# Sums of weight blocks formed once in the first group and kept in DRAM, with the lows moved from GpSimd to VectorE

## The chip, the core and the metric

The kernel runs on one core of a Trainium2 chip. A core has TensorE (PE: matmuls, and PEld: the loads of their stationary operand), VectorE (DVE), ScalarE (ACT), GpSimd (POOL) and SyncE (SP, which here only starts transfers), and 16 DMA engines. PE, DVE, ACT and POOL each run their instructions in the order written; they meet through semaphores. Weights and intermediate rows live in DRAM, operands in SBUF, matmul results in eight PSUM banks. The metric is the device time of one launch in microseconds (us).

## The reference

Three stages run one after the other: a decayed linear attention, a gated feed-forward over 3072 tokens, and a layer of eight experts with one expert per token. The change lies in the second stage. Cut to what matters:

```python
def _moe_ref(x, w_a, w_b, w_out):        # x 3072x512; w_a, w_b 512x1536; w_out 1536x512
    a = x @ w_a
    b = x @ w_b
    return (a * b @ w_out)
...
    x = _moe_ref(x=x, **moe_kwargs)
    return _moe2_ref(x=x, **moe2_kwargs) # argmax gate over 8 experts, relu(x @ w1[e]) @ w2[e]
```

## The kernel before

**Number format.** Every float32 operand of a matmul is split into a rounded high part (made by ACT with a copy into the matmul's type) and the low rest (operand minus high, made by DVE or POOL). A product is then three matmuls: high by high, high by low, low by high.

**Stages.** Attention takes the span up to 78 us. The feed-forward treats six groups of 512 tokens. Group 0 (78 to 177 us) runs plainly: for each of the KF = 12 blocks f of 128 hidden units, 24 matmuls give x @ w_a and x @ w_b, DVE multiplies them (line 1363), ACT and DVE split the product g, and 12 matmuls of the block before add g @ w_out. Two passes follow: pass 0 takes groups 1 and 2 together, pass 1 groups 3 and 4. Then group 5 runs as group 0 did (584 to 691 us), and the experts take the rest. Between the passes, and behind the second one, TensorE works off the second group's product with w_out (`down2(0)` to `down2(11)`, line 1465, 12 matmuls each) and a few small products of the expert gate, among them `pe_yT`, `pe_partial`, `pe_logits` and `pe_rank`. The second of these stretches is called the transition below.

**A step of a pass.** For each f a pass forms the 2 by 2 block product of the weights [A11 A12; A21 A22] with two groups of tokens by a scheme of seven half-size products instead of eight. Its operands are the plain blocks A11, A12 and A22, the sums S1 = A21 + A22, S2 = S1 - A11, S3 = A11 - A21 and S4 = A12 - S2 (`ws_hi`, `ws_lo`; two sets, used in turn), and seven like sums of x (`xs_hi`, `xs_lo`, once per pass). Weights come with 512 KB per step in four transfers (`load_ws`) into one buffer `ws_raw`, two steps ahead. The seven products go into three PSUM banks in the order P1, P2, U2, P7, U4, C12, C22, six matmuls each (line 1436), with two halves of `down1` (line 1450) in between, so a step has 54 matmuls. `pe_pass` waits ahead of the last product for `c22_done`, because DVE still has to read bank 2:

```python
            product(n, bank[0], S4, B22, False)
            pe.wait_ge(c22_done, n + 1)
            product(n, bank[2], A22, T4, False)
```

**DVE in a pass** (`dve_pass`, order written by hand): the low of the last g1, then c11 (line 1300), three `dots`, c22 (line 1304, writes `g2_raw`), a dot, the product of the second gate (line 1308), a dot, c21 (1314), the product of the first gate (1317), the remaining dots. A dot (line 1273) multiplies 128 rows of y by one row of gate weights with the sum kept; 64 of these per pass do the expert gate of the group before, five or six in a step. Both of its inputs are in SBUF; those of lines 1300, 1304 and 1314 are one PSUM bank and one SBUF tile.

**POOL in a pass** (`ws_rest`, line 947): the four sums and the lows of the blocks, 512 + 256 + 1024 columns, for the step after; once the steps of a pass are through, the lows of the second group's gated product (`g2_lo`, line 977). **ACT** makes the highs and copies three partial results out of PSUM for DVE (`u_sb`, line 986, and others). **SP** starts every load, in the order of `sp_pass`, and stops at the waits written there.

**Around the second pass's end.** SP asks for w_a and w_b again, for group 5 (`load_wab`, 24 transfers of 256 KB, four for each pair of blocks f), stores y, and behind the wait for `down2_done` of turn 8 loads x of group 5. ACT and DVE split blocks 0 to 5 of these weights in the transition and blocks 6 to 11 in group 5 (`split_wab_hi`, `split_wab_lo`, line 388).

## Time and profile before

| | us |
|---|---|
| three timed runs | 1042.32, 1044.56, 1040.54; median 1042.32 |
| the profiled execution, its own time | 1039.91 |
| its span, first to last instruction | 1038.1 |
| busy PE / DVE / ACT / POOL in the span | 996.4 / 663.9 / 355.5 / 365.4 |
| mean granted TensorE clock, as a share of full speed | 0.995 |

1.8 us of the profiled execution lie outside the span. TensorE is busy for 96% of it, though that counts modelled ends of matmuls. The page cuts the span in 40 slices of 26 us and gives the busy share of each in tenths; the steps of the passes are slices 8 to 13 and 16 to 20, where POOL stands at 6 or 7 and DVE mostly at 8 or 9:

```
PE   8999998899999999999999799999999999999998
DVE  4554355698997669899945488767554636354542
POOL 5760003677667457666723000001211111221111
```

A matmul of 512 columns starts 0.227 us after the one before it when nothing is waited for (12.24 us for the 54 of a step); the mean of a group of matmuls shows their latency, not this pace. "[1.20 <-DVE g_raw L1304]" behind an instruction says that its engine was idle for 1.20 us ahead of it and what ended that.

### The profile page before, as it was taken

What the parts mean: (1) busy time and instruction counts of PE and PEld (TensorE: products, weight loads), DVE (VectorE), ACT (ScalarE), POOL (GpSimd) and SP (SyncE); (2) the same over time, 40 slices, a digit from 0 to 9 for tenths busy, and PEclk for the clock granted to TensorE, in tenths of its full rate; (3) what the DMA queues carried; (4) which work ended last, traced back from release to release, by engine and by line L of the source; (5) the groups of instructions that cost most, each with busy time, mean ns of one, the idle gap of its engine ahead of it and who ended that gap; (6) DMA issues with size and microseconds to landing.
All of it is one profiled execution on the core that took longest, in us unless ns stands there. A gap on an engine that the chain in (4) does not pass through costs nothing.

```text
span 1038.1 us, 17311 instructions
## 1 busy us (share of the span) xinstructions
PE 996.4 (96%) x5662; PEld 814.1 (78%) x5663; DVE 663.9 (64%) x1165; ACT 355.5 (34%) x597; POOL 365.4 (35%) x296
## 2 busy tenths in 40 slices
PE   8999998899999999999999799999999999999998
PEld 6888887677778777777788687788888888888886
DVE  4554355698997669899945488767554636354542
ACT  2544343333333523333333323131433424233431
POOL 5760003677667457666723000001211111221111
PEclk9999999999999999999999899999999999999999
DMA  9998830322211522222139443121744334344311
GB/s 363 377 343 292 212 81 19 93 72 71 72 55 48 156 55 63 81 73 66 36 83 220 113 143 98 35 61 32 295 154 164 121 119 143 102 163 169 118 36 37
DMA packets 86328, 130.69 MB, mean 126 GB/s; under 512 B 10485, under 2 KB 58037, under 8 KB 85632
## 3 DMA queue, kind: packets, MB, share of 16 engines
q1 hardware_dynamic: 81488, 115.99, 37.1%
q0 software_dynamic: 4480, 13.91, 4.0%
q8 instruction: 29, 0.48, 0.2%
q14 instruction: 27, 0.22, 0.1%
q10 hardware_dynamic: 304, 0.09, 0.0%
HBM read 112.10 MB, written 18.66 MB: 126 GB/s over the span
## 4 chain that ended last, share of the span: by engine, by line
PE 65%; DVE 20%; issue 8%; ACT 3%; DMA 2%; SPq 1%; POOL 1%; ACTq 0%; DVEq 0%; POOLq 0%
PE bank L1866 15%; PE bank L1890 14%; DVE products L1273 11%; PE bank L1416 8%; PE bank L1436 8%; PE bank L1465 4%; PE bank L1540 4%; PE bank L1450 3%; PE bank L1874 2%; PE bank L601 2%; PE bank L631 2%; DVE c_sb L1300 1%; DVE g_raw L1304 1%; PE bank L722 1%; DVE probs L559 1%
## 5 line engine op out<-in xcount | busy, mean ns | idle before, releaser
L1273 DVE SCALAR_TENSOR_TENSOR products<-y_sb,gate_row 128x512 f32<-128x512 f32 x192 | 196.6, 1024 | 13.3 <-ACT y_sb L1057 4.8
L1866 PE MATMUL bank<-w,xe 128*128 (+1 forms) x648 | 158.9, 399 | 0.2 <-issue 0.2
L1436 PE MATMUL bank<-xs_hi,ws_hi 128*128 128x512 f32 x336 | 133.4, 397 | 20.4 <-DVE g_raw L1304 15.1
L1866 PEld LDWEIGHTS bank<-w,xe 128*128 128x128 f32 x648 | 119.4, 188 | 27.8 <-issue 1.5
L1436 PE MATMUL bank<-xs_hi,ws_lo 128*128 128x512 f32 x336 | 130.9, 390 | 0.0
L1436 PE MATMUL bank<-xs_lo,ws_hi 128*128 128x512 f32 x336 | 130.9, 389 | 0.0
L1811 POOL DMA_INDIRECT out<-ye,idx_scatter x26 | 26.9, 1034 | 240.7 <-DVE ye L1769 232.7
L1436 PEld LDWEIGHTS bank<-xs_hi,ws_hi 128*128 128x128 f32 x336 | 63.0, 188 | 42.8 <-DVE g_raw L1304 23.3
L1806 POOL DMA_INDIRECT xg<-x_rows,idx_gather x28 | 35.2, 1255 | 147.8 <-DMA x_rows<-t_scale 95.7
L1890 PE MATMUL bank<-w_hi,hT_hi 128*128 (+1 forms) x208 | 83.7, 402 | 0.2 <-issue 0.2
L1890 PE MATMUL bank<-w_hi,hT_lo 128*128 (+1 forms) x208 | 81.3, 391 | 0.0
L1890 PE MATMUL bank<-w_lo,hT_hi 128*128 (+1 forms) x208 | 81.1, 390 | 0.0
L1595 DVE TENSOR_TENSOR hT_lo<-bank,hT_hi 128x512 fp32r<-128x512 f32 x52 | 33.6, 685 | 72.6 <-ACT hT_hi L1735 72.6
L1416 PE MATMUL bank<-x_hi,wab_hi 128*128 128x512 f32 x192 | 75.1, 391 | 0.2 <-issue 0.2
L1416 PE MATMUL bank<-x_lo,wab_hi 128*128 128x512 f32 x192 | 74.8, 390 | 0.0
L1416 PE MATMUL bank<-x_hi,wab_lo 128*128 128x512 f32 x192 | 74.7, 389 | 0.0
L1436 PEld LDWEIGHTS bank<-xs_hi,ws_lo 128*128 128x128 f32 x336 | 63.1, 188 | 13.4
L953 POOL TENSOR_TENSOR ws_sum<-ws_raw 128x256 f32<-128x256 f32 x24 | 18.8, 782 | 155.4 <-PE bank L1416 82.1
L1436 PEld LDWEIGHTS bank<-xs_lo,ws_hi 128*128 128x128 f32 x336 | 63.1, 188 | 12.3
L966 POOL TENSOR_TENSOR ws_lo<-ws_sum,ws_hi 128x1024 fp32r<-128x1024 f32 x24 | 61.6, 2568 | 12.6 <-ACT ws_hi L944 10.4
L1735 ACT CAST hT_hi<-bank 128x512 fp32r<-128x512 f32 x52 | 28.0, 589 | 104.3 <-PE bank L1874 102.3
L1728 ACT ACTIVATE h_sb<-bank 128x512 f32<-128x512 f32 x54 | 31.5, 596 | 90.9 <-PE bank L1866 90.9
(234 smaller groups left out, 2024.5 us busy)
## 6 DMA issues: line engine op xcount, KB each, us to landing
raw<-in_w SPq DMA_DIRECT2D x64, 512.0 KB, 5.9
rows<-in_steps SPq DMA_DIRECT2D x20, 768.0 KB, 7.7
wab_raw<-in_weights SPq DMA_DIRECT2D x48, 256.0 KB, 9.3
gate_row<-xT_dram SPq DMA_DIRECT2D x48, 256.0 KB, 3.9
ws_raw<-in_weights SPq DMA_DIRECT2D x96, 128.0 KB, 2.9
rows<-in_steps SPq DMA_DIRECT2D x24, 256.0 KB, 8.6
x_rows<-y_sb SPq DMA_DIRECT2D x6, 1024.0 KB, 8.6
xT_dram<-x_all SPq DMA_DIRECT2D x5, 1024.0 KB, 12.7
```

Source lines behind the costliest of these rows:

```text
L966: nc.gpsimd.tensor_tensor(low[:, S1:S4 + 1], to[:, S1:S4 + 1], high[:, S1:S4 + 1].bitcast(F32), ALU.subtract).then_inc(ws_lo_done, 1)
L1273: nc.vector.scalar_tensor_tensor(products, y_sb[:, t], 1.0, gate_row[e % GATE_SLOTS], ALU.mult, ALU.mult, accum_out=L3[:, t, e:e + 1]).the ...
L1416: ins = nc.tensor.matmul(to, wab(w, f, j), x[s][:, k, :], start=(k == 0 and m == 0), stop=(k == KD - 1 and m == 2))
L1436: ins = nc.tensor.matmul(to, w[n % 2][:, a, k], x[:, b, k], start=(opens and k == 0 and m == 0), stop=(k == 1 and m == 2), skip_group_chec ...
L1450: ins = nc.tensor.matmul(bank[4 + t], gp[:, n % 2, toks], wo(w, f), start=(f == 0 and m == 0), stop=(f == KF - 1 and m == 2))
L1465: ins = nc.tensor.matmul(bank[t], gp[:, toks], wo(w, f), start=(f == 0 and m == 0), stop=(f == KF - 1 and m == 2))
L1540: ins = nc.tensor.matmul(bank[4 + t], gp[:, f % 2, toks], wo(w, f), start=(f == 0 and m == 0), stop=(f == KF - 1 and m == 2))
L1595: nc.vector.tensor_tensor(low[:, 4 * o:4 * o + 4].rearrange("p k t -> p (k t)"), bank[2 + o], high[:, 4 * o:4 * o + 4].rearrange("p k t -> ...
L1728: nc.scalar.activation(h_sb[:, o * 512:(o + 1) * 512], bank[o], ACT.Relu).then_inc(h_read, 1)
L1806: nc.gpsimd.indirect_dma_start(out=xg_first[s] if i < FIRST else xg[s], out_offset=None, in_=x_rows[0:rows_there], in_offset=bass.Indirect ...
L1866: ins = nc.tensor.matmul(bank[o], x[:, s, k, :], w[:, bass.ds(half + (k * FE + o * 512), 512)], start=(k == 0 and m == 0), stop=(k == KD - ...
L1890: ins = nc.tensor.matmul(bank[5 + s], h[:, k, :], w[:, bass.ds(half + k * DM, DM)], start=(k == 0 and m == 0), stop=(k == KE - 1 and m == 2))
```

## The change

- **Sums once.** The sums S1 to S4 of blocks f = 2 to 11 are formed in group 0 by DVE from the weights that lie there (`kept_sums`, four subtracts or adds of 128x256), split by ACT (`kept_high`) and DVE (`kept_low`, 128x1024 each), and stored by a transfer that POOL starts (`pool_ff`), 1 MB per block, into `s_kept` in DRAM. Both passes load high and low of the next step's block from there (`load_kept`, two transfers of 512 KB on SP's queue, one step ahead).
- **Fresh sums.** For f = 0 and 1 of each pass DVE forms sums and lows in the pass itself (`ws_sums`, `ws_sums_low`).
- **Lows of the plain blocks** (512 + 256 columns) go from POOL to DVE in every step (`ws_low`), between c11 and the dots. POOL keeps the subtract of `g2_lo` and the starting of the stores.
- **The end of pass 1.** SP loads the weights of two of the six pairs of blocks, stores y, loads x of group 5 behind `down2_done` of turn 4 instead of 8, and then the four other pairs. All splits of these weights are made in the transition; group 5 has none. ACT makes the highs of `g2` 10 and 11 ahead of x's split.
- **Small products between the passes** move two or three `down2` later: `pe_partial` from behind `down2(4)` to behind `down2(5)`, `pe_logits` behind `down2(7)`, `pe_rank` behind `down2(10)`.

The semaphores of DVE's gate results are merged into one, `gated`. The diff, cut to its core:

```diff
+FRESH = 2
+KEPT = KF - FRESH
...
+    s_kept = nc.dram_tensor("s_kept", (KEPT, P, 2, 4 * 2 * P), F32, kind="Internal").ap()
...
-    XS_MIX_AT = {7: (0, 1), 8: (2, 3)}
+    XS_MIX_AT = {6: (0,), 7: (1,), 8: (2, 3)}
...
     def load_ws(sp, n):
...
+            sp.wait_ge(ws_lo_done, 2 * n)
...
+    def load_kept(sp, n):
+
+        if n % KF >= FRESH:
+            if n < KF:
+                sp.wait_ge(s_out, 16 * (n - FRESH + 1))
+            ws_set_free(sp, n)
+            for h, to in enumerate((ws_hi, ws_lo)):
+                sp.dma_start(to[n % 2][:, S1:S4 + 1].bitcast(F32).rearrange("p a k t -> p (a k t)"), s_kept[n % KF - FRESH][:, h]).then_inc(s_in[n % 2], 16)
...
-            for q in range(HALVES):
+            for q in range(2):
                 load_wab(sp, q)
         store_y(sp, first)
+        if p + 1 == len(PASSES):
+            sp.wait_ge(down2_done, p * TURNS + 4)
+            load_x(sp, GROUPS - 1, 1)
+            for q in range(2, HALVES):
+                load_wab(sp, q)
         store_scale(sp, first - 1)
-        if p + 1 == len(PASSES):
-            sp.wait_ge(down2_done, p * TURNS + 8)
-            load_x(sp, GROUPS - 1, 1)
...
+    def four_sums(dve, to, parts, mixed, base):
+
+        a11, a12, a21, a22 = parts
+        v = nc.vector
+        v.tensor_tensor(to[0], a21, a22, ALU.add).then_inc(mixed, 1)
+        v.tensor_tensor(to[2], a11, a21, ALU.subtract).then_inc(mixed, 1)
+        dve.wait_ge(mixed, base + 1)
+        v.tensor_tensor(to[1], to[0], a11, ALU.subtract).then_inc(mixed, 1)
+        dve.wait_ge(mixed, base + 3)
+        v.tensor_tensor(to[3], a12, to[1], ALU.subtract).then_inc(mixed, 1)
...
+    def ws_low(dve, n):
+
+        high, low = ws_hi[n % 2], ws_lo[n % 2]
+        dve.wait_ge(ws_hi_done, 2 * n + 2)
+        nc.vector.tensor_tensor(low[:, A11:A12 + 1], ws_raw[:, 0:2], high[:, A11:A12 + 1].bitcast(F32),
...
+    def kept_sums(dve, f):
+
+        j = f - FRESH
+        dve.wait_ge(wab_in[f // 2], 4 * 16)
+        if j >= 3:
+            dve.wait_ge(s_out, 16 * (j - 2))
...
     def pool_ff(pool):
-        ws_rest(pool, 0)
+        for j in range(KEPT):
+            pool.wait_ge(s_lo_done, j + 1)
+            if j:
+                pool.wait_ge(s_out, 16 * j)
+            pool.dma_start(s_kept[j], s_both[j % 3].bitcast(F32).rearrange("p h a k t -> p h (a k t)")).then_inc(s_out, 16)
...
         else:
-            for f in range(6, 9):
+            act.wait_ge(product_done, PRODUCTS * KF * (p + 1))
+            for f in range(6, 10):
                 for q in range(2 * f - 12, 2 * f - 10):
-                    act.wait_ge(product_done, PRODUCTS * KF * (p + 1))
                     split_wab_hi(act, q, 1)
                 g2_high((f,))
-            g2_high((9,))
-        act_exp(act, first)
-        g2_high((10,))
-        if p + 1 == len(PASSES):
-            act.wait_ge(down2_done, p * TURNS + 4)
+            act_exp(act, first)
+            g2_high((10, 11))
+            act.wait_ge(down2_done, p * TURNS + 8)
             split_x_hi(act, 1, 1)
-        g2_high((11,))
+            for q in range(8, KF):
+                split_wab_hi(act, q, 1)
...
                 if first and f + 2 < KF:
+                    kept_sums(dve, f + 2)
                     split_w_lo(dve, f + 2)
+                if first and FRESH <= f + 1 < KF:
+                    kept_low(dve, f + 1)
...
-            pe.wait_ge(ws_lo_done, 3 * (n + 1))
+            pe.wait_ge(ws_lo_done, 2 * (n + 1))
+            if f < FRESH:
+                pe.wait_ge(s_lo_done, sums_before(n) + 1)
+            else:
+                pe.wait_ge(s_in[n % 2], 32 * (kept_before(n) // 2 + 1))
...
         pe_yT(pe, first)
-        down2(3)
-        down2(4)
+        for f in range(3, 6):
+            down2(f)
         pe_partial(pe, first, yT_pass)
-        down2(5)
+        for f in range(6, 8):
+            down2(f)
         pe_logits(pe, first, part_pass)
-        for f in range(6, 9):
+        for f in range(8, 11):
             down2(f)
         pe_rank(pe, first)
-        for f in range(9, KF):
+        for f in range(11, KF):
             down2(f)
```

DVE's order in the third step of the first pass (f = 2), from c11 (c_sb) to c21; `products,L_61` is a dot, g_raw is `g2_raw`. Before:

```order
L1300 TENSOR_TENSOR c_sb<-bank,p_sb 128x512
L1273 SCALAR_TENSOR_TENSOR products,L_61<-y_sb,gate_row_137 128x512
L1273 SCALAR_TENSOR_TENSOR products,L_61<-y_sb,gate_row_138 128x512 x2
L1304 TENSOR_TENSOR g_raw<-bank,u_sb 128x512
L1273 SCALAR_TENSOR_TENSOR products,L_61<-y_sb,gate_row_138 128x512
L1308 TENSOR_TENSOR g_raw<-bank,g_raw 128x512
L1273 SCALAR_TENSOR_TENSOR products,L_61<-y_sb,gate_row_138 128x512
L1314 TENSOR_TENSOR g_sb<-bank,u_sb 128x512
```

and with the change:

```order
L1372 TENSOR_TENSOR c_sb<-bank,p_sb 128x512
L1001 TENSOR_TENSOR ws_lo_126<-ws_raw,ws_hi_124 128x512
L1003 TENSOR_TENSOR ws_lo_126<-ws_raw,ws_hi_124 128x256
L1343 SCALAR_TENSOR_TENSOR products,L_61<-y_sb,gate_row_143 128x512
L1343 SCALAR_TENSOR_TENSOR products,L_61<-y_sb,gate_row_144 128x512 x2
L1378 TENSOR_TENSOR g_raw<-bank,u_sb 128x512
L1343 SCALAR_TENSOR_TENSOR products,L_61<-y_sb,gate_row_144 128x512
L1382 TENSOR_TENSOR g_raw<-bank,g_raw 128x512
L1343 SCALAR_TENSOR_TENSOR products,L_61<-y_sb,gate_row_144 128x512
L1388 TENSOR_TENSOR g_sb<-bank,u_sb 128x512
```

Two lows of the next step's weights, 512 and 256 columns, now stand between c11 and the three dots, ahead of the sum (g_raw<-bank,u_sb) that TensorE's last product waits for.

DVE's order at the end of the first step of the first pass (f = 0), where no dots remain. Before:

```order
L1273 SCALAR_TENSOR_TENSOR products,L_61<-y_sb,gate_row_135 128x512
L1308 TENSOR_TENSOR g_raw<-bank,g_raw 128x512
L1314 TENSOR_TENSOR g_sb<-bank,u_sb 128x512
L1317 TENSOR_TENSOR g_sb<-c_sb,g_sb 128x512
L1289 TENSOR_TENSOR g_lo<-g_sb,g_hi 128x512
```

and with the change:

```order
L1343 SCALAR_TENSOR_TENSOR products,L_61<-y_sb,gate_row_141 128x512
L1382 TENSOR_TENSOR g_raw<-bank,g_raw 128x512
L1388 TENSOR_TENSOR g_sb<-bank,u_sb 128x512
L1391 TENSOR_TENSOR g_sb<-c_sb,g_sb 128x512
L1009 TENSOR_TENSOR ws_lo_126<-ws_sum_128,ws_hi_124 128x1024
L1359 TENSOR_TENSOR g_lo<-g_sb,g_hi 128x512
```

A low of 128x1024, that of the sums formed afresh for the second step, now stands behind the product of the first gate, the last of DVE's work in that step; TensorE's second step begins behind it (`s_lo_done`).

SP's order behind the last step of the second pass. Before:

```order
L805 DMA gate_row_138<-xT_dram 128x512
L365 DMA wab_raw<-in_weights 64x4x256 x24
L824 DMA x_rows<-y_sb 128x4x512
L798 DMA x_rows<-t_scale 128x4x1
L356 DMA x_raw<-xT_dram 128x4x128 x4
L805 DMA gate_row_135<-xT_dram 128x512
```

and with the change:

```order
L849 DMA ws_hi_124<-s_kept 128x1024
L849 DMA ws_lo_126<-s_kept 128x1024
L377 DMA wab_raw<-in_weights 64x4x256 x8
L853 DMA x_rows<-y_sb 128x4x512
L368 DMA x_raw<-xT_dram 128x4x128 x4
L377 DMA wab_raw<-in_weights 64x4x256 x16
L812 DMA x_rows<-t_scale 128x4x1
L819 DMA gate_row_141<-xT_dram 128x512
```

The four loads of x moved ahead of sixteen of the twenty-four weight loads, and the store of t_scale went behind them all.

## Rows read from the trace of the kernel before

**Rows 1.** TensorE's waits, whole span: us in total, times, longest.

```profile
PE bank L1436 <- DVE g_raw L1304: 15.1, 18, 2.6
PE bank L1465 <- POOL g_lo L977: 5.8, 1, 5.8
PE bank L1436 <- issue: 3.2, 1, 3.2
PE bank L1247 <- DVE part_first L1251: 2.4, 1, 2.4
...
PE bank L1113 <- DVE yT_pass L1279: 1.0, 1, 1.0
PE bank L1119 <- DVE part_pass L1124: 1.0, 1, 1.0
```

**Rows 2.** Chain that ended last: start us, us, what.

```profile
326.44 6.80 PE bank L1436 x30
...
548.51 5.46 PE bank L1465 x24
...
578.72 5.49 PE bank L1465 x12
```

**Rows 3.** Timeline, 213 to 218 us: start, us, engine, line, operation.

```profile
213.72 0.59 ACT L986 COPY u_sb<-bank 128x512 f32<-128x512 f32 x1 [1.18 <-PE bank L1436]
...
213.76 2.62 POOL L966 TENSOR_TENSOR ws_lo<-ws_sum,ws_hi 128x1024 fp32r<-128x1024 f32 x1 [0.18 <-POOL ws_lo L962]
...
214.17 2.76 DVE L1273 SCALAR_TENSOR_TENSOR products<-y_sb,gate_row 128x512 f32<-128x512 f32 x1
...
216.01 0.39 PE L1436 MATMUL bank<-xs_hi,ws_lo 128*128 128x512 f32 x1
...
216.87 0.68 DVE L1304 TENSOR_TENSOR g_raw<-bank,u_sb 128x512 f32<-128x512 f32 x1
...
217.60 0.50 PE L1436 MATMUL bank<-xs_hi,ws_hi 128*128 128x512 f32 x1 [1.20 <-DVE g_raw L1304]
```

**Rows 4.** Stretches: window, length, busy us by engine, clock, DMA share, GB/s.

```profile
183.70:337.00 153.30, 143.85 (x622) 115.58 (x623) 130.81 (x216) 50.76 (x87) 106.10 (x84) 1.00 0.26 69
...
535.00:584.00 49.00, 43.23 (x196) 34.65 (x195) 24.00 (x55) 18.97 (x32) 15.48 (x11) 0.94 0.92 194
```

**Rows 5.** Groups of VectorE, first pass: busy us, mean ns, idle before.

```profile
L1273 DVE SCALAR_TENSOR_TENSOR products<-y_sb,gate_row 128x512 f32<-128x512 f32 x64 | 76.3, 1192 | 6.2 <-ACT y_sb L1057 4.8
...
L1304 DVE TENSOR_TENSOR g_raw<-bank,u_sb 128x512 f32<-128x512 f32 x12 | 8.2, 684 | 2.7 <-ACT u_sb L986 2.7
```

**Rows 6.** Groups of VectorE, group 5.

```profile
L1273 DVE SCALAR_TENSOR_TENSOR products<-y_sb,gate_row 128x512 f32<-128x512 f32 x62 | 42.9, 691 | 3.6 <-ACT y_sb L1049 1.2
...
L388 DVE TENSOR_TENSOR wab_lo<-wab_raw,wab_hi 128x1024 fp32r<-128x1024 f32 x6 | 7.4, 1226 | 1.5 <-ACT wab_hi L375 1.5
```

**Rows 7.** Groups of VectorE, group 0.

```profile
L1363 DVE TENSOR_TENSOR g_sb<-bank,b_sb 128x512 f32<-128x512 f32 x12 | 8.3, 692 | 32.9 <-PE bank L1416 32.9
```

**Rows 8.** Groups over the whole span, one of VectorE.

```profile
L572 DVE TENSOR_TENSOR states<-state_dec,bank 128x256 f32<-128x256 f32 x16 | 6.7, 416 | 9.2 <-ACT state_dec L518 9.2
```

**Rows 9.** Timeline, the way into the first pass.

```profile
177.74 2.34 POOL L966 TENSOR_TENSOR ws_lo<-ws_sum,ws_hi 128x1024 fp32r<-128x1024 f32 x1 [0.18 <-POOL ws_lo L962]
...
180.18 0.47 PE L1436 MATMUL bank<-xs_hi,ws_hi 128*128 128x512 f32 x1 [3.24 <-issue]
```

**Rows 10.** DMA issues: tensor, count, KB each, median us from issue to landing.

```profile
x_rows<-y_sb SPq DMA_DIRECT2D x6, 1024.0 KB, 8.6
xT_dram<-x_all SPq DMA_DIRECT2D x5, 1024.0 KB, 12.7
```

**Rows 11.** Timeline, the way out of the second pass.

```profile
574.40 2.18 ACT L890 CAST x_hi<-x_raw 128x512 fp32r<-128x512 f32 x4 [12.08 <-DMA x_raw<-xT_dram]
...
577.18 1.49 POOL L977 TENSOR_TENSOR g_lo<-g_raw,g_hi_ring 128x512 fp32r<-128x512 f32 x1 [12.84 <-ACT g_hi_ring L1001]
```

**Rows 12.** A stretch while weights are loaded again, columns as in rows 4.

```profile
540.00:562.00 22.00, 22.00 (x113) 17.63 (x112) 10.80 (x23) 11.80 (x18) 9.44 (x8) 1.00 1.13 229
```

More of the change, by code:

```diff
@@ L230, in build, with g2_at @@
     ws_sum = [place(f"ws_sum{i}", (P, PRODUCTS, 2, P), where=w_lo_at + sets_at + i * half_bytes) for i in range(2)]
+    s_at = (x1_at, x1_at + 2 * 8 * P * 4, small_at + 8 * P * 4 * 2)
+    s_sum = [place(f"s_sum{r}", (P, 4, 2, P), where=a + 8 * P * 4) for r, a in enumerate(s_at)]
+    s_both = [place(f"s_both{r}", (P, 2, 4, 2, P), F32R, where=a) for r, a in enumerate(s_at)]
+    def g2_at(p, f):
+        return (f + 4) % 8 if p and f < 8 else f
     def g2_hi(f):
@@ new lines, in ws_sums @@
+    def ws_sums(dve, n):
+        if n % KF < FRESH:
+            dve.wait_ge(ws_in, 64 * (n + 1))
+            ws_set_free(dve, n)
+            four_sums(dve, [ws_sum[n % 2][:, S1 + j] for j in range(4)], [ws_raw[:, j] for j in range(4)], s_mixed, 4 * sums_before(n))
+    def ws_low(dve, n):
+        high, low = ws_hi[n % 2], ws_lo[n % 2]
+        dve.wait_ge(ws_hi_done, 2 * n + 2)
+        nc.vector.tensor_tensor(low[:, A11:A12 + 1], ws_raw[:, 0:2], high[:, A11:A12 + 1].bitcast(F32),
+                                ALU.subtract).then_inc(ws_lo_done, 1)
+        nc.vector.tensor_tensor(low[:, A22], ws_raw[:, 3], high[:, A22].bitcast(F32), ALU.subtract).then_inc(ws_lo_done, 1)
@@ new lines, in ws_sums_low @@
+    def ws_sums_low(dve, n):
+        if n % KF < FRESH:
+            high, low = ws_hi[n % 2], ws_lo[n % 2]
+            dve.wait_ge(s_hi_done, sums_before(n) + 1)
+            nc.vector.tensor_tensor(low[:, S1:S4 + 1], ws_sum[n % 2][:, S1:S4 + 1], high[:, S1:S4 + 1].bitcast(F32),
+                                    ALU.subtract).then_inc(s_lo_done, 1)
+    def kept_sums(dve, f):
[3 more added lines that the diff above has]
+            dve.wait_ge(s_out, 16 * (j - 2))
+        cols = slice((f % 2) * P, (f % 2 + 1) * P)
+        four_sums(dve, [s_sum[j % 3][:, i] for i in range(4)], [wab_raw[:, f // 2, 2 * i:2 * i + 2, cols] for i in range(4)],
+                  s_mixed, 4 * j)
+        dve.wait_ge(s_mixed, 4 * j + 4)
@@ L1072, in group @@
                     xs_high(act, 0, XS_HI_AT[f])
+                if first and f == KF - 2:
+                    ws_high(act, 0, 0)
+                    ws_high(act, 0, 1)
                 if not first:
-                    if f + RELOADED < KF:
-                        act.wait_ge(down2_done, len(PASSES) * TURNS)
-                        split_wab_hi(act, f + RELOADED, 1)
                     if f in AT_W1_HI:
@@ L1083, in group @@
             if first:
-                for part in range(3):
-                    ws_high(act, 0, part)
+                ws_high(act, 0, 2)
             else:
@@ L1329, in dve_pass @@
         else:
-            for q in range(2):
+            for q in range(3):
                 split_wab_lo(dve, q, 1)
@@ L1335, in dve_pass @@
         else:
-            for q in range(2, 4):
+            for q in range(3, 5):
                 split_wab_lo(dve, q, 1)
@@ L1343, in dve_pass @@
         else:
-            for q in range(4, RELOADED):
+            for q in range(5, 7):
                 split_wab_lo(dve, q, 1)
@@ L1347, in dve_pass @@
         if p + 1 == len(PASSES):
+            split_wab_lo(dve, 7, 1)
             split_x_lo(dve, 1, 1)
         dve_scale(dve, first, link)
+        if p + 1 == len(PASSES):
+            for q in range(8, KF):
+                split_wab_lo(dve, q, 1)
         assert count[0] == LINKS, count
@@ L1367, in group @@
                 if first and f + 2 < KF:
+                    kept_sums(dve, f + 2)
                     split_w_lo(dve, f + 2)
+                if first and FRESH <= f + 1 < KF:
+                    kept_low(dve, f + 1)
                 if first and f == 0:
@@ L1375, in group @@
                     xs_low(dve, 0, XS_LO_AT[f])
+                if first and f == KF - 2:
+                    ws_sums(dve, 0)
+                    ws_low(dve, 0)
+                if first and f == KF - 1:
+                    ws_sums_low(dve, 0)
                 if not first:
-                    if f + RELOADED < KF:
-                        split_wab_lo(dve, f + RELOADED, 1)
                     known = TILES - TG
```

133 lines of the change are left out of this document (70 added, 63 removed).

## The prediction

> **What bounds the kernel now.** I read TensorE's waits first, then the chain that ended last, then single steps. TensorE loses little in few places: 15.1 us in 18 waits for the sum that line 1304 makes (c22), 5.8 at one place behind the second pass, 3.2 at the way into the first pass, 2.4 in group 5, and two of 1.0 between the passes [rows 1]. In the chain, 30 matmuls of a step take 6.80 us, so 0.227 each and 12.24 for a step's 54; 24 matmuls of `down2` take 5.46, but the last 12 alone take 5.49 [rows 2], at a lower clock: the stretch around them was granted 0.94 on the mean [rows 4].
>
> Why c22 comes late shows in the third step [rows 3]. The third dot starts at 214.17 and takes 2.76 us, although ScalarE's copy that c22 needs is done at 214.31. GpSimd's 128x1024 low starts at 213.76 and ends at 216.38; the dot ends half a us behind it. c22 itself, which reads one PSUM bank and one SBUF tile, takes its usual 0.68. All dots of the pass show it: 64 take 1192 ns on the mean beside a GpSimd that is busy for 106.10 of 153.30 us [rows 4, 5]; in group 5, where GpSimd has next to nothing to do, 62 of the same shape take 691 ns [rows 6]; c22 is at 684 ns beside a busy GpSimd [rows 5]. So a VectorE operation with both inputs in SBUF and GpSimd's work hold each other up, and it is GpSimd's sums and lows that make c22 late.
>
> **The steps of the passes.** The idle time counts from the modelled end of a matmul, 0.39 after its start, while the next could start after 0.227: in rows 3 the starts lie 1.59 apart, so 1.36 are lost where 1.20 are shown, 0.16 more. The 18 waits cost 15.1 + 18 x 0.16 = 18.0 us. The longest, 2.6, falls where dots wait for copies of y (VectorE waits 4.8 us for those [rows 5]); of this one I let only 1.1 go. The other 17 cost 12.5 + 2.7 = 15.2.
>
> Do they go? VectorE gets two lows of 512 and 256 columns ahead of the dots, which I take at 0.69 + 0.42 = 1.11 us (rows 6 for 512, rows 8 for 256), and loses GpSimd as neighbour. From the end of c11 at some 211.8 (two dots of 1.19 [rows 5] back from the third one's start at 214.17 [rows 3]) the order is 1.11 of lows, three dots of 0.74 with their hand-over, and 0.68 of c22: 211.8 + 1.11 + 2.22 + 0.68 = 215.8. TensorE can take the last product at 216.01 + 0.23 = 216.24 [rows 3]. So it is in time by 0.4 us, and by some more since c11's own start was pushed back by a dragged low. The waits go as long as a dot takes under some 0.87 us; the row for a dot without GpSimd says 0.69. VectorE's work in a step with 5.3 dots is then 5.3 x 0.74 + 7 operations of 0.69 + 0.42 = 9.2 of 12.24 us, so it doesn't become the bound. Gain: 15.2 + 1.1 = **16.3**.
>
> **What the fresh sums cost.** In the second step of each pass the first product waits for the 128x1024 low of the sums, which stands behind the last gate product of the step before, and that step has no `down1` to cover it. Behind the last matmul come its tail and hand-overs, 0.3 (0.16 of tail, and 0.05 from c22's end to the next matmul in rows 3, twice), c21 at 0.68, the product at 0.69 and the low at 1.23 [rows 5, 6]: 2.9 us, twice: **-5.8**. Before, GpSimd had the low done by then. Bounds: -5 without any pause between the operations, -9 if a dragged low takes 2.76 as the dot in rows 3.
>
> **The way into the first pass.** The 3.24 us that TensorE stands there [rows 9] end as GpSimd's low of the first step's sums ends, 177.74 + 2.34; this chain goes, +3.4 with the 0.16. In its place VectorE works more in group 0. It had 32.9 us of idle time there [rows 7]; it gets ten blocks of four 128x256 sums at 0.42 [rows 8] and a low of 1.23 [rows 6], 2.9 each, and 4.0 for the first step's weights (1.7, 0.69 + 0.42, 1.23): 33. Nothing is left on the whole, and the sums and lows of x fall on the last blocks. In block 8 it has the gate's product and low (1.38), 1.7 of sums, two weight lows (1.23 + 0.69), the kept low (1.23) and two blocks of x sums (2.46): 8.7, and with hand-overs some 9.2 against 8.16 for TensorE's 36 matmuls. Blocks 9 and 10 are like it, so the last gate product comes 2.8 to 3.7 us late. Together **-0.5**, bounds -2.5 and +1.5.
>
> **Stores and loads of the kept sums.** A store of 1 MB per block of 8.16 us, one after another, and VectorE waits for the third before: some 9.8 us of cover. Writing 1 MB took 8.6 us from issue to landing in the median at one place and 12.7 at another [rows 10]; the one of 12.7 lies in the attention, where weights come in beside it, so I take 8.6 and the cost as nothing. A load of 1 MB per step is asked for a step ahead, 12.24 us; by the same rows it is hidden by 3.6 us or late by half a us. I take nothing; late in 20 steps it would be -10.
>
> **Between the passes.** The small products now stand two or three `down2` later, each 2.73 us of cover; the waits for yT_pass and part_pass, 1.0 each [rows 1], go: 2 x (1.0 + 0.16) = **+2.3**.
>
> **Behind the second pass and in group 5.** Before, x came last: ScalarE waits 12.08 us for its load, splits it until 576.6, then makes the high of the last g2, GpSimd its low until 578.67, and TensorE starts at 578.72 [rows 11]. That costs 5.8 + 0.16, and the next 12 matmuls 5.49 where the pace is 2.73: 8.7 in all. With the change x comes ahead of two thirds of the weights; but ScalarE now splits weights ahead of the highs of g2 that `down2(8)` and `down2(9)` need. With 2 MB of weights, 1 MB of y, 1 MB of x at the 229 GB/s of this stretch [rows 12], the third pair of blocks is there some 23 us behind the pass's end and the fourth at 28, plus about 2 us to be seen. Two splits of 1.1 and a high of 0.55 on ScalarE (by its 2.18 for four times 512 columns) and GpSimd's 1.49 [rows 11] follow: `down2(8)` at some 30, where TensorE comes at 26, and `down2(9)` about 2 late again; 0.8 more at x's low. New waits 6.5, at a clock that I assume stays up. Gain 8.7 - 6.5 = 2.2. In group 5 VectorE no longer makes six lows of 1226 ns [rows 6], 7.4 us, ahead of its chain to `part_first`; TensorE's wait of 2.4 for that [rows 1] goes, +2.6. Together **+4.8**, bounds -2 (waits of 10, the clock falling again) and +10 (no new wait).
>
> **The sum.** 16.3 - 5.8 - 0.5 + 2.3 + 4.8 = 17.1 us, against the profiled execution's own 1039.9: 1022.8. That execution lies 2.4 below the median of the three runs and 0.6 below their lowest, so I put the new median half way, at **1024**.
>
> **Rivals.** *The weights behind x are the new wait.* If the pairs land 3 us later each than I take, as 9 or 10 us from issue to landing in a full queue would make them, `down2(8)` to `down2(10)` wait 12 to 14 us in all and the clock falls as it did behind the 5.8 us wait [rows 2, 4]: 1030 to 1035. For it speaks that the stretch's DMA is full (1.13 in rows 12). *The end comes out better*, with all weights in time: 1015 to 1018; that needs over 229 GB/s, which nothing in this stretch shows.
>
> *Stores that hold up group 0 (slower).* Place: VectorE's wait ahead of the sums of blocks 3 to 9 of the kept ten. From 9.8 us per store on it is late, and beyond 8.16 each block adds the rest, since the stores go one after another. At 12.7 [rows 10] this is 2.9 + 6 x 4.5 = 30 us: 1053. It takes the gain away at about 11 us. Against it: the row of 8.6 is the nearer one, since those stores of y stand in the feed-forward too. By rows, each store has room to start: VectorE is idle for some 1.5 us right behind a kept low in the blocks up to 7 (8.16 less 1.38 + 1.7 + 1.92 + 1.23 and half a us of hand-overs), and only those stores are waited for by VectorE. The Trainium skill, page "SBUF — State Buffer", section "SBUF: two separate sides", speaks for this rival: a transfer that GpSimd starts needs descriptors that GpSimd writes, and it can't write them while VectorE holds the port pair that they share, so the transfer seems blocked until VectorE's operation is over. If by that rule a store moved only while VectorE stands and waits, seven times 8.6 less 1.5 us would be added: 50, some 1074; no row here shows a GpSimd store beside a full VectorE.
>
> *Dots stay slow (slower).* If it isn't GpSimd that drags them but, say, the addresses in the passes, operations with two SBUF inputs keep some 1.2 us. VectorE's step is then 5.3 x 1.24 + 4 x 0.68 + 4 x 1.05 = 13.5 of 12.24 us, 24 x 1.3 = 31 lost where 18 are lost now, the other terms +0.8: 1052. Against it stand the half us in rows 3 and the 691 ns in rows 6, from the same line.
>
> **How the numbers follow.** Forecast, 1018 to 1029: 0.60. Weights behind x: 0.14. Better end: 0.08. Kept loads late, 1030 to 1036: 0.06. Stores: 0.07, part of it near no change. Dots slow: 0.05. The range of 8 in 10 takes the first three and cuts their far ends: 1015 to 1034. A run of this kernel can be told from no change by about 0.5%, 5 us; faster than that: 0.86, within: 0.06, slower: 0.08.
>
> **What would show it.** In the profile after: line 1343 (the dots) near 0.69 to 0.75 us in the passes, and TensorE's waits for g_raw down to one or two; two waits of about 2.9 us for VectorE's ws_lo (line 1009), at the second steps; no TensorE wait for the loads of s_kept; TensorE's waits for GpSimd's g_lo at the ninth and tenth `down2`; no wait for part_first above 1 us; group 0 ending within 3 us of before. Dots above 0.9 us, or waits for the stores in VectorE's rows, would make the prediction wrong.

## The result

The changed kernel takes 1034.6 us in the median (1032.8 to 1037.5) against 1042.3 before: a ratio of 0.9931, 95% interval 0.9918 to 0.9944. The gain is 7.7 us where 18 were forecast, and the time lies just above the range. The profiled execution took 1033.3 us with a span of 1031.5; the table compares it with the profiled execution of the kernel before, whose span was 6.6 us longer.

Where the time went is read from the first matmul of each stage in the two timelines (group 0's, the first pass's, the first `down2`, and so on). The table gives the stretch from one such start to the next, in us.

| stretch | before | after | difference | forecast |
|---|---|---|---|---|
| attention | 78.6 | 78.7 | +0.1 | 0 |
| group 0, to the first product | 101.6 | 112.2 | +10.6 | +0.5 |
| first pass | 158.3 | 151.1 | -7.3 | -10.5 for both |
| between the passes | 42.4 | 42.6 | +0.2 | -2.3 |
| second pass | 154.8 | 148.8 | -6.1 | (above) |
| behind it, to group 5 | 48.3 | 48.2 | -0.1 | -2.2 |
| group 5 and the experts | 454.1 | 450.0 | -4.1 | -2.6 |

The passes and group 5 gave more than forecast, 17.5 us together; group 0 took 10.6 back, and the two stretches of `down2` gave nothing.

TensorE's longest waits after, over the whole span (us in total, times, longest), to be read beside [rows 1]:

```profile
PE bank L1631 <- DVE g_lo L1445: 9.3, 3, 4.1
PE bank L1522 <- issue: 5.5, 2, 2.8
PE bank L1551 <- POOL g_lo L1042: 4.9, 2, 2.5
PE bank L1536 <- DVE g_lo L1359: 2.7, 2, 2.0
PE bank L1522 <- DVE g_raw L1378: 1.8, 1, 1.8
```

The 18 waits for c22 have become one. The dots, which answer to [rows 5], in the first pass:

```profile
L1343 DVE SCALAR_TENSOR_TENSOR products<-y_sb,gate_row 128x512 f32<-128x512 f32 x64 | 44.0, 687 | 5.0 <-ACT y_sb L1126 3.6
```

687 ns instead of 1192, as in [rows 6]. The wait for part_first is gone too. The first row is new in its size: 9.3 us for the low of the gated product, 8.1 of them in group 0, where the kernel before has no such wait, and 1.3 in group 5. What VectorE itself waits for in group 0 (before, it waited 32.9 us for TensorE there [rows 7] and for no transfer):

```profile
DVE xs_raw L946 <- DMA xs_raw<-xT_dram: 8.4, 1, 8.4
...
DVE s_sum L984 <- DMA s_kept<-s_both: 5.2, 2, 3.0
```

And the timeline there: VectorE stands 8.43 us at the first sum of x, ahead of the gate's product of block 7, and so TensorE stands ahead of `down` of block 7; later the last gate's product comes late as well.

```profile
147.94 1.22 DVE L946 TENSOR_TENSOR xs_raw<-xs_raw 128x1024 f32<-128x1024 f32 x1 [8.43 <-DMA xs_raw<-xT_dram]
149.08 0.68 DVE L1443 TENSOR_TENSOR g_sb<-bank,b_sb 128x512 f32<-128x512 f32 x1
...
183.48 0.68 DVE L1443 TENSOR_TENSOR g_sb<-bank,b_sb 128x512 f32<-128x512 f32 x1
```

```profile
185.60 0.80 PE L1631 MATMUL bank<-wo_hi,g_hi 128*128 128x512 f32 x1 [4.03 <-DVE g_lo L1445]
```

Each of these waits costs more than itself. Stretches of group 0 and, last, of the one behind the second pass (window, length, then busy us and instruction counts of PE, PEld, DVE, ACT, POOL, then TensorE's granted clock, the DMA share, GB/s):

```profile
100.00:120.00 20.00, 20.00 (x89) 16.54 (x89) 12.94 (x22) 9.27 (x14) 1.10 (x2) 1.00 1.06 330
...
152.00:158.00 6.00, 6.00 (x16) 4.70 (x16) 5.27 (x7) 1.94 (x4) 0.53 (x1) 0.55 0.19 79
181.00:191.00 10.00, 5.97 (x16) 4.44 (x15) 8.66 (x16) 2.19 (x3) 0.00 (x0) 0.69 0.25 79
536.00:581.00 45.00, 39.37 (x181) 31.13 (x180) 17.84 (x36) 21.61 (x33) 15.17 (x11) 0.96 0.88 197
```

Behind the first wait the granted clock is 0.55, near the lower level of 1.2 GHz, for 6 us, and 0.69 around the second. So group 0's account is two waits of 4.2, counted from start to start; 0.7 for the slow first matmul behind each; some 2.7 for 6 us at 0.55; and some 2 for the last 12 matmuls. Less the 3.4 of [rows 9], which did go, that is 10.4 of the 10.6. In the first row, at 100 to 120 us, the DMA engines are full (share 1.06). They were so before, too (1.05), but now they move 330 GB/s for 275: the stores come on top of a full load, and something must come later.

### The profile page after: what moved, and what is told of

Read it like the earlier page. It is cut to its first block, busy times and chain, and to the rows that moved or that the text cites. A ratio compares the mean times of both kernels' runs of the same rounds, so it can differ in the third digit from the quotient of the medians.

```text
span 1031.5 us, 17289 instructions
## 1 busy us (share of the span) xinstructions
PE 996.3 (97%) x5662; PEld 818.5 (79%) x5663; DVE 641.3 (62%) x1283; ACT 344.7 (33%) x587; POOL 155.3 (15%) x138
## 3 DMA queue, kind: packets, MB, share of 16 engines
q1 hardware_dynamic: 87248, 136.97, 42.9%
## 4 chain that ended last, share of the span: by engine, by line
PE 80%; DMA 7%; DVE 6%; SPq 4%; issue 2%; ACT 1%; POOL 1%; DVEq 0%; ACTq 0%; POOLq 0%
PE bank L1522 22%; PE bank L1957 15%; PE bank L1981 14%; PE bank L1536 6%; PE bank L1502 5%; PE bank L1551 4%; PE bank L1631 4%; PE bank L1965 2%; DMA xT_dram<-x_all 2%; DMA rows<-in_steps 2%; SPq L377 2%; PE bank L643 1%; PE bank L613 1%; PE bank L736 1%; DMA xT_dram<-gates_T 1%
## 5 line engine op out<-in xcount | busy, mean ns | idle before, releaser
L1343 DVE SCALAR_TENSOR_TENSOR products<-y_sb,gate_row 128x512 f32<-128x512 f32 x192 | 132.1, 688 | 9.2 <-ACT y_sb L1126 3.6
L748 DVE CAST xe<-bank 128x512 fp32r<-128x512 f32 x27 | 18.6, 689 | 64.0 <-PE bank L736 64.0
L1052 ACT COPY u_sb<-bank 128x512 f32<-128x512 f32 x48 | 28.2, 587 | 81.1 <-PE bank L1522 81.1
```

Of the source, the lines that this page charges most:

```text
L1052: nc.scalar.copy(to, bank[0]).then_inc(snap_read, 1)
L1343: nc.vector.scalar_tensor_tensor(products, y_sb[:, t], 1.0, gate_row[e % GATE_SLOTS], ALU.mult, ALU.mult, accum_out=L3[:, t, e:e + 1]).the ...
```

## The experiments

Three theories of group 0. A: the stores of the kept sums slow the loads that stand ahead of x on SP's queue, and VectorE waits for x. B: VectorE's own new work, as much as its whole idle time, is too much. C: the order on the queue, not the traffic, makes x late. The table shows the stretches of all runs, in us, each from one profile. Stretches that an edit doesn't touch differ by up to 1.7, so less than 2 us isn't read from one profile. The 1.7 is TensorE's clock: behind the same waits of 1.98 and 2.76 us it was granted 0.50 in e1_xs_first (343.7 to 347 and 395 to 398 us), and 1.00 in the changed kernel. The kernel before was timed again beside each set of runs, at 1042.0 to 1044.6 us, so totals are best compared by their ratio to it. Runs without a ratio were executed once, and only their stretches are used.

| | group 0 | pass | between | pass | to group 5 | rest |
|---|---|---|---|---|---|---|
| after | 112.2 | 151.1 | 42.6 | 148.8 | 48.2 | 450.0 |
| e1_xs_first | 107.2 | 150.9 | 44.2 | 150.3 | 48.1 | 450.0 |
| e2_no_store | 101.8 | 150.8 | 44.2 | 150.3 | 47.7 | 473.8 |
| e3_low_early | 112.0 | 148.8 | 40.3 | 146.2 | 46.6 | 450.1 |
| e4_gpsimd_busy | 111.5 | 165.1 | 42.6 | 150.3 | 48.3 | 449.9 |
| e5_third_pair | 112.4 | 150.8 | 44.3 | 150.2 | 43.9 | 450.1 |
| e7_all | 107.2 | 148.8 | 40.3 | 146.2 | 45.7 | 450.0 |
| e8_four_fresh | 101.8 | 148.8 | 40.3 | 146.2 | 42.9 | 450.1 |
| e9_six_fresh | 101.0 | 148.9 | 40.3 | 146.3 | 45.7 | 450.1 |
| e10_ten_fresh | 100.3 | 149.7 | 40.3 | 146.2 | 44.5 | 449.9 |
| e11_act_queue | 104.6 | 149.2 | 40.3 | 146.2 | 44.5 | 450.5 |

**x ahead of the gate rows (e1_xs_first).**

```diff
+                for h in range(2):
+                    sp.wait_ge(a_done, 2 * h + 2)
+                    load_xs(sp, 0, h)
                 store_gates_T(sp)
                 load_gate_rows(sp, 0, range(GATE_SLOTS))
-                for h in range(2):
-                    sp.wait_ge(a_done, 2 * h + 2)
-                    load_xs(sp, 0, h)
```

> The loads of x for the first pass (xs_raw) go ahead of the gate's stores and rows on SP's queue, some 15 us earlier. Theory A: in the changed kernel group 0 is 10.6 us longer because VectorE waits 8.4 us for xs_raw, which the stores of the kept sums delay; then that wait is gone here, group 0 (first matmul of it to first product of the pass, 112.2 us now) falls to 102 to 105 and the time by 7 to 10 us, to some 1025. Rival B: VectorE's own new work in group 0 (33 us, as much as its idle time) is the cause and the wait for xs_raw only stands where it shows; then group 0 stays at 109 to 112 and the time within 3 us.

1029.7 us, ratio to before 0.9858 (0.9842 to 0.9875). The wait for xs_raw is gone and group 0 is 5.0 us shorter, but not at the 102 to 105 that theory A wanted. VectorE now waits longer for the stores themselves, and TensorE once, at the end of the group:

```profile
DVE s_sum L984 <- DMA s_kept<-s_both: 8.8, 3, 5.6
```

```profile
PE bank L1631 <- DVE g_lo L1445: 5.6, 1, 5.6
```

**Stores cut (e2_no_store).**

```diff
-                sp.dma_start(..., s_kept[n % KF - FRESH][:, h]).then_inc(s_in[n % 2], 16)
+                sp.dma_start(..., s_kept[0][:, h]).then_inc(s_in[n % 2], 16)
...
+            wide = 4 * 2 * P if j == 0 else 16
-            pool.dma_start(s_kept[j], ...)
+            pool.dma_start(s_kept[j][:, :, 0:wide], ...[:, :, 0:wide]).then_inc(s_out, 16)
```

> Nine of the ten stores of kept sums are cut to a 64th of their size and both passes load the first kept block ten times, so the sums used are not the right ones; every wait and operation stays. Theory A: without the stores' traffic the loads ahead of xs_raw run as before the change, xs_raw lands at about 136 to 138 us instead of 148, VectorE's wait for it shrinks to under 1 us, and group 0 falls to 102 to 105 us, as with the earlier loads. Rival B: group 0 stays at 109 to 112. Rival C (the queue order, not the traffic, made the loads late): xs_raw lands at 146 or later here as well.

With every VectorE operation in place and SP's order untouched, group 0 is 101.8 us: all but 0.3 us of the loss is gone, and VectorE's wait for x is 1.09:

```profile
138.54 1.23 DVE L946 TENSOR_TENSOR xs_raw<-xs_raw 128x1024 f32<-128x1024 f32 x1 [1.09 <-DMA xs_raw<-xT_dram]
```

That speaks against B and C: it is the stores' traffic. But theory A is only half of it. With x early (e1_xs_first) group 0 is still 5.4 us longer than here, by VectorE's waits for the stores themselves. (The total of 1049 says nothing, since the wrong sums change which experts are chosen: the first product of the experts takes 696 matmuls instead of 648, and the rest grew to 473.8.) The transfers asked for between 96 and 122 us show how x comes late. In the changed kernel (KB each, median us from issue to landing):

```profile
s_kept<-s_both POOLq DMA_DIRECT2D x3, 1024.0 KB, 10.3
wab_raw<-in_weights SPq DMA_DIRECT2D x10, 256.0 KB, 14.0
```

and in the kernel before, between 96 and 131 us:

```profile
q1 hardware_dynamic: 6628, 9.00, 91.3%
...
wab_raw<-in_weights SPq DMA_DIRECT2D x10, 256.0 KB, 11.6
```

SP's queue already filled 91% of the engines' time there. A megabyte more per block pushed back the weights, which took 2.4 us longer to land (12.7 in e2_no_store, where one store keeps its size), then the gate rows behind them, then x, asked for at 124.6 before, 132.2 after and 127.4 in e2_no_store (the timelines' rows on SP's queue).

The wait has a second condition: the change has VectorE form the first sum of x in block 6, the kernel before in block 7. VectorE was there at 139.5; a block of 8.16 us later it would have come at some 147.7, by this estimate, with the last of x there at 147.9. Leaving that sum in block 7 was not tried.

**The queue of the stores (e11_act_queue)**, with the four edits of e7_all below.

```diff
     def pool_ff(pool):
-        for j in range(KEPT):
-            pool.wait_ge(s_lo_done, j + 1)
...
+                if first and f >= FRESH:
+                    j = f - FRESH
+                    act.wait_ge(s_lo_done, j + 1)
...
+                    act.dma_start(s_kept[j], ...).then_inc(s_out, 16)
```

> The four edits with all ten stores of two fresh blocks, but started from ScalarE's queue at about the same places instead of GpSimd's. If the early stores take 10 to 11 us because GpSimd cannot write their descriptors beside VectorE, they land in 5 to 7 us here, VectorE's waits for them (9.4 us) go and group 0 falls from 107.2 to 102 or 103. If the traffic of the weights is what slows them, they take 9 to 11 us here too and group 0 stays at 106 or more.

Group 0 is 104.6 us, between the two expectations, and VectorE's waits for stores fall from 9.4 to 6.2 us. The stores asked for from 96 to 122 us and from 150 to 180 us, first from GpSimd (e7_all), then from ScalarE:

```profile
s_kept<-s_both POOLq DMA_DIRECT2D x3, 1024.0 KB, 10.6
```

```profile
s_kept<-s_both POOLq DMA_DIRECT2D x4, 1024.0 KB, 4.1
```

```profile
s_kept<-s_both ACTq DMA_DIRECT2D x3, 1024.0 KB, 9.9
```

```profile
s_kept<-s_both ACTq DMA_DIRECT2D x3, 1024.0 KB, 4.2
```

Early stores, while the DMA engines are full (1.06 in both), take some 10 us from either queue; late ones, beside a VectorE that is busy for 27.2 of 30 us in both kernels, take 4.1 and 4.2. So it is the other traffic that makes the early stores slow, and not the queue that they start from. The Trainium skill, page "SBUF — State Buffer", section "SBUF: two separate sides", says that a transfer started by GpSimd seems blocked while VectorE holds the port pair that the two share. No such block shows in these rows; whether VectorE's operations here hold that pair was not tried. From ScalarE's queue the first three stores took 0.6, 0.7 and 1.2 us less, 2.5 of the 2.6 us by which the group is shorter. That is one profile of each, and its cause was not told apart.

**The low of the fresh sums (e3_low_early)**: `ws_sums_low(dve, n + 1)` goes from behind the first gate's product to behind c22.

```diff
             v.tensor_tensor(g2_raw[:, g2_at(p, f)], bank[2], u4_sb, ALU.add).then_inc(gated, 1)
+            if n + 1 < STEPS_DONE:
+                ws_sums_low(dve, n + 1)
             dots(dve, g, cuts[0], cuts[1])
...
-            if n + 1 < STEPS_DONE:
-                ws_sums_low(dve, n + 1)
             dots(dve, g, cuts[2], d1)
```

> The 128x1024 low of the fresh sums goes from behind the first gate's product to right behind c22 in the step before. If the two waits of 2.9 us at the second steps are the low's place in VectorE's order, both go, and the time falls by 5 to 6 us, to 1028 or 1029. Rival: the copies of y, which hold up VectorE in that first step, are what ends last; then the first of them stays and about 3 us are gained.

1026.6 us, ratio 0.9835 (0.9818 to 0.9853). That is 8.2 us less than the changed kernel by the two spans and some 10 by the ratios, more than expected. In the changed kernel the second step stands as the prediction had it, c21, product, low, TensorE:

```profile
203.98 0.69 DVE L1388 TENSOR_TENSOR g_sb<-bank,u_sb 128x512 f32<-128x512 f32 x1 [0.54 <-PE bank L1522]
...
204.77 0.69 DVE L1391 TENSOR_TENSOR g_sb<-c_sb,g_sb 128x512 f32<-128x512 f32 x1
205.38 1.22 DVE L1009 TENSOR_TENSOR ws_lo<-ws_sum,ws_hi 128x1024 fp32r<-128x1024 f32 x1
...
206.70 0.47 PE L1522 MATMUL bank<-xs_hi,ws_hi 128*128 128x512 f32 x1 [2.76 <-issue]
```

Without it the passes are 2.3 and 2.6 us shorter (4.9 for the 5.8 summed), and the stretch between them 2.3 as well, which no theory had. The changed kernel shows why, at the end of the first pass:

```profile
342.19 1.22 DVE L1009 TENSOR_TENSOR ws_lo<-ws_sum,ws_hi 128x1024 fp32r<-128x1024 f32 x1
...
343.62 1.29 POOL L1042 TENSOR_TENSOR g_lo<-g_raw,g_hi_first 128x512 fp32r<-128x512 f32 x1 [4.45 <-ACT g_hi_first L1067]
...
343.95 0.98 DVE L1268 TENSOR_SCALAR g<-g 128x4 f32<-128x4 f32 x1
...
344.87 3.02 POOL L1042 TENSOR_TENSOR g_lo<-g_raw,g_hi_ring 128x512 fp32r<-128x512 f32 x2
...
345.18 0.97 DVE L1270 TENSOR_TENSOR t_scale<-g,g 128x4 f32<-128x4 f32 x1
346.07 0.68 DVE L1359 TENSOR_TENSOR g_lo<-g_sb,g_hi 128x512 fp32r<-128x512 f32 x1
...
346.80 0.50 PE L1536 MATMUL bank<-wo_hi,g_hi 128*128 128x512 f32 x1 [1.98 <-DVE g_lo L1359]
```

The low for the second pass's first step (342.19), then small steps of the gate, two of which take 0.97 and 0.98 beside a GpSimd at work on g2's lows, stand ahead of the low of the last first gate (346.07) that `down1` needs. In the kernel before, the same two steps run just ahead of GpSimd's lows, which start at 340.19 there:

```profile
339.70 0.17 DVE L1198 TENSOR_SCALAR g<-g 128x4 f32<-128x4 f32 x1 [0.35 <-ACT g L1098]
...
340.12 0.16 DVE L1200 TENSOR_TENSOR t_scale<-g,g 128x4 f32<-128x4 f32 x1
```

So the low of 1.22 us costs twice: by itself, and by pushing these steps into GpSimd's work. In e3_low_early, without it, they begin ahead of GpSimd's start at 341.70 and take 0.17 and 0.16 again, and the wait of 1.98 is gone.

**GpSimd busy again (e4_gpsimd_busy).**

```diff
+        for f in range(1, KF):
+            pool.wait_ge(product_done, PRODUCTS * f)
...
+            for k in range(11):
...
+                nc.gpsimd.tensor_tensor(idle_sb[2 + c % 2], idle_sb[0], idle_sb[1], ALU.add).then_inc(pad_done, 1)
```

> GpSimd gets eleven 128x256 adds of idle data in each of the steps 2 to 12 of the first pass, some 8.6 us per step, on tiles that nothing else uses; the second pass has none. If GpSimd's work is what drags VectorE's operations with two SBUF inputs, the dots (line 1343) of the first pass go from 0.69 to 1.1 or 1.2 us and TensorE's waits for c22 come back there, 1 to 2 us in each of 11 steps, so the pass is 10 to 22 us longer; the dots of the second pass stay at 0.69. If the dots were slow for another reason, both passes stay as they are.

The first pass is 14 us longer. The dots of the first pass and of the second, in the same execution:

```profile
L1355 DVE SCALAR_TENSOR_TENSOR products<-y_sb,gate_row 128x512 f32<-128x512 f32 x60 | 57.8, 964 | 1.2
```

```profile
L1355 DVE SCALAR_TENSOR_TENSOR products<-y_sb,gate_row 128x512 f32<-128x512 f32 x64 | 44.0, 688 | 1.4
```

and TensorE's waits in the first pass:

```profile
PE bank L1534 <- DVE g_raw L1390: 8.2, 10, 1.8
```

c22 itself, with one input in PSUM, isn't dragged in that pass:

```profile
L1390 DVE TENSOR_TENSOR g_raw<-bank,u_sb 128x512 f32<-128x512 f32 x11 | 7.5, 681 | 0.0
```

That is the reason given for the main gain, shown both ways: GpSimd's work on tiles that nobody shares drags the dots by 40% and brings the waits for c22 back; without it they go. The dots stay under the 1.1 expected; the adds here are of 256 columns and end sooner than the 128x1024 low of [rows 3], which was not tried apart.

**The third pair of weights (e5_third_pair)**: `range(2)` becomes `range(3)` ahead of the store of y, and `range(2, HALVES)` behind x `range(3, HALVES)`.

> Only SP's order behind the second pass changes: the third pair of weight blocks is asked for ahead of the store of y instead of behind x. If the transition's gain was lost because SP stands at its waits for y and for down2 while the DMA engines run dry, so that ScalarE waits 10.7 us for the third pair, the pair lands by 550 us of the trace instead of 561, TensorE's first wait for GpSimd's g_lo (2.5 us) goes and the second shrinks, and the stretch from the pass's last product to group 5 falls from 49.6 to 44 to 46 us. Rival (the DMA engines' rate is the limit): the fourth pair, or x, is later by as much, and the stretch stays within 1 us.

The stretch falls from 48.2 to 43.9 us, start of the first `down2` to group 5. In the changed kernel ScalarE waits for the third and the fourth pair, and TensorE for what follows:

```profile
561.35 1.99 ACT L387 CAST wab_hi<-wab_raw 128x1024 fp32r<-128x1024 f32 x2 [10.74 <-DMA wab_raw<-in_weights]
...
565.95 2.00 ACT L387 CAST wab_hi<-wab_raw 128x1024 fp32r<-128x1024 f32 x2 [2.09 <-DMA wab_raw<-in_weights]
```

SP's queue explains it. Behind two pairs it stands 4.7 us at its wait for y and, with y's store asked for, 7.4 at its wait for the fourth `down2`. Only then does it ask for x, and behind x for the third pair, at 551.98. From 547.6 to 550.9 the DMA engines stand still.

```profile
SPq L368 <- PE bank L1551: 7.4, 1, 7.4
SPq L853 <- ACT y_sb L1126: 4.7, 1, 4.7
```

```profile
542.07 0.38 SPq L853 DMA_DIRECT2D x_rows<-y_sb  x1
...
549.91 2.03 SPq L368 DMA_DIRECT2D x_raw<-xT_dram  x4
...
551.98 1.27 SPq L377 DMA_DIRECT2D wab_raw<-in_weights  x2
```

One pair fits into that time. With it TensorE's first wait of 2.5 us is gone, one of 2.2 for the next pair stays, and the granted clock stays at 1.00, where it was 0.96. So the first wait was SP's order and not the DMA engines' rate; what the second would need was not tried.

**All four (e7_all)**: the three edits above and `g1_low` of the last step ahead of the gate's small steps (`DOT_STEPS`).

> Four edits together: xs_raw ahead of the gate rows, the fresh low behind c22, the third pair ahead of y's store, and the low of the last first-gate product ahead of the gate's small steps at a pass's end. If they add up, by the single runs: group 0 107 us (5 less than in the changed kernel), the passes 147.4 and 145 (2.4 less each), the first transition 2.3 less, the second 4 to 5 less: 1033 less 16 to 17, some 1017. If the second transition doesn't move, 1020 or 1021.

1016.7 us, ratio 0.9746 (0.9723 to 0.9768). By the spans it is 14.5 us less than the changed kernel, for the 16 to 17 expected. Group 0, the passes and the stretch between them add up, but the fourth edit adds nothing that shows: that stretch is 40.3 us with it and without it. The stretch to group 5 is 45.7 us, not the 43.9 of e5_third_pair: one wait of 3.4 us for GpSimd's g_lo stands there, with the clock at 0.50 behind it (557.4 to 560.6 us). Group 0 still loses 5.6 us.

**Fewer kept sums (e8_four_fresh, e9_six_fresh, e10_ten_fresh)**: the four edits with `FRESH = 4`, 6 and 10, and `kept_sums` only from block FRESH on.

> As the four edits together, but the sums of blocks 2 and 3 are no longer kept: they too are formed afresh in each pass, so group 0 has 5.8 us less for VectorE and stores 8 MB instead of 10, the first of them two blocks later, behind the densest weight loads. If the rest of group 0's loss is VectorE waiting for the early stores (8.8 us in three waits), those waits fall under 3 us and group 0 comes to 101 to 103 us; the passes pay for four more fresh steps at most 1.5 us each if VectorE's spare 3 us per step don't hold. So 4 to 6 us less than the four edits together if they hold, none or a loss if they don't.

1012.0 us, ratio 0.9706 (0.9682 to 0.9731), 4.7 less than with ten stores; group 0 101.8 us, and VectorE no longer waits for stores. The passes hold.

> As with four fresh blocks, but six are formed afresh in each pass and six kept. Group 0 (101.8 us with four fresh blocks) loses another 5.8 us of VectorE work and 2 MB of stores; its last wait of 1.9 us should go, to 98.5 to 100 us. VectorE's step with fresh sums is 9.2 + 2.9 = 12.1 of 12.24 us by the sum of its operations; if that holds, the passes stay at 147.4 and 144.9 and the time falls by 2 to 3 us, to 1009. If it doesn't, each pass gets waits of up to 1 us in four more steps and the time stays or rises.

1012.8 us, ratio 0.9709 (0.9683 to 0.9735). The passes hold again; the gain of 2 to 3 us did not come, since group 0 only fell to 101.0. TensorE's wait of 1.8 us at the last block stays, as with four: VectorE's work in the last blocks is the same.

> As before, but only two blocks are kept and ten are formed afresh in each pass, so next to nothing is stored or loaded. If keeping sums is what makes the gain, the passes grow by 0.5 to 1 us in each of 16 more steps and the time rises to 1018 or more. If the gain is that GpSimd leaves VectorE alone, and VectorE has the time to form them, the time stays within 2 us of six fresh blocks.

1013.6 us, ratio 0.9727 (0.9702 to 0.9751), the same as with four or six within the intervals. With sums formed in ten steps of twelve, the stretch from step 2 on in each pass:

```profile
191.00:327.00 136.00, 135.93 (x595) 111.99 (x595) 119.89 (x275) 44.52 (x77) 1.28 (x1) 0.99 0.32 86
380.00:513.00 133.00, 132.79 (x588) 110.02 (x588) 113.88 (x266) 42.67 (x74) 1.29 (x1) 1.00 0.25 76
```

VectorE is busy for 119.9 of 136 us and TensorE still doesn't wait. So keeping the sums in DRAM isn't what makes the kernel faster: VectorE has the time to form them in each pass, once GpSimd leaves it alone. What is left is that GpSimd's sums and lows are gone, 2.7% together with the four edits and the change's other moves. Taking them off GpSimd alone was not tried on the kernel before; e4_gpsimd_busy gives its size, 14 us in one pass.

## Why the prediction was wrong

The sum was 17.1 us; between the two profiles there are 6.6. Group 0 alone is 10.1 us off. The four other errors, two of them 2.9 and 1.5 better and two 2.5 and 2.1 worse, nearly cancel, which is luck. The time lies where two rivals stood (weights behind x, 1030 to 1035; kept loads late, 1030 to 1036), but by neither's mechanism: the kept loads were never waited for, and the third and fourth pair cost 4.9 us of waits and not 12 to 14.

- **The steps of the passes** held in mechanism: dots at 0.69, c22 in time, no wait for the loads of s_kept (4.1 and 5.0 us in the median), two waits of 2.76 at the fresh lows. 13.3 us came where 16.3 - 5.8 = 10.5 stood; the rest, small waits in the first step of the pass and slower matmuls behind each wait of before, wasn't in the sum and wasn't told apart further.
- **Stores and loads of the kept sums** is the step that failed. It took a store at 8.6 us against 9.8 of cover, put the cost at nothing, and never asked what else is on the DMA engines at 96 to 131 us, where the queue of before was full, nor who waits for what stands behind in it. The runs showed two costs. x, behind the weights on that queue, comes late, and VectorE waits 8.4 us for it; with x early, 5.0 us come back. And the early stores take 10.3 us in the median and go one after another, while a block takes 8.16. The cover was some 11.5 us (the first store was asked for at 96.9, and VectorE came to its buffer at 108.4 without a wait), but the second and the third store each had to wait for the one before, and VectorE waited 5.2 us for these two. Without the stores' traffic all but 0.3 us of the 10.6 are gone. The rival on the stores named the right stretch and the second cost, with the rule that the stores go one after another, but not the loads behind them. The signs that the prediction named against itself came: group 0 ended 10.6 us later and not within 3, and waits for stores stand in VectorE's rows.
- **The way into the first pass** came to the sum: e2_no_store, with all of that work, is at 101.8 us where 102.1 was summed. But the last gate product is late by less than the 2.8 to 3.7 summed: TensorE waits 1.8 us for it, and the last 12 matmuls, at a granted clock of 0.63, take 4.4 us for 2.73. The step left out that the change also moves the first sum of x one block forward (`XS_MIX_AT` from block 7 to block 6) while the stores move x back.
- **Between the passes**: the waits for yT_pass and part_pass did go, though the small products stand one or two `down2` later, not two or three; a new one of 2.0 for g_lo (line 1359) came in their place. The step looked at the small products that were moved and not at the fresh low that now stands ahead of that subtract and pushes the gate's small steps into GpSimd's g2 lows.
- **Behind the second pass**: the waits had the places forecast and nearly the size (4.9 in two for 5.7, and 0.4 of 0.8 for x's low), but by two errors that cancel: the third pair was seen 29.6 us behind the pass's end, not 25, since SP stood at its waits, and TensorE came for it at 31, not 26. 0.8 more came for g_lo at the start, and the clock that was assumed to stay up fell again: 0.96 on the mean over 45 us, for 0.94 over 49 before [rows 4]. A gain of 2.2 became none.
- **Group 5** gave 4.1 for 2.6: part_first went as forecast, and besides it three short waits for g_lo, 1.6 us, became one of 1.3, and the 0.6 us at the lower clock with which the group began before are gone. What is left of the 1.5 wasn't told apart.

## What to carry to other kernels

Before a transfer is called hidden, look at the DMA share in the stretch where it runs and follow the queue to the last transfer behind it: the one that somebody waits for pays. A move from GpSimd to VectorE can be worth more than the work moved, because what stays on VectorE gets faster. And when a change does two things, try each alone: here the traffic that came with the kept sums took back 10.6 of the 17.5 us gained, and ten of twelve blocks' sums need not be kept at all.
